# q and k of later head pairs turned by VectorE in 32x32 blocks, their remainders made by GpSimd

### Which function is being tuned?

```
B, H, S, D = 2, 8, 768, 64
q_bits = (einsum('bhsd,dk->bhsk', q, proj) > 0); k_bits the same of k     # 6 bits
mask = q_bucket[:, :, :, None] == k_bucket[:, :, None, :]
scores = where(mask, q @ k.T / sqrt(D), -1e9)
attn = softmax(scores)
attn_out = attn @ v
x = moe(attn_out as 1536 x 512)          # 8 experts, 512 -> 1024 -> 512
out = g(x @ w_in) @ w_out                # 512 -> 2048 -> 512
```

### Which lines change?

For pairs 1 to 7 TensorE no longer turns q and k. A tile is now q or k of one head (four per pair). Four DMAs load it, one per quadrant of 32 partitions, with the rows laid out so that turning each 32x32 block where it lies gives the whole turned tile; the runs are 1408 bytes. VectorE turns the tile from SBUF to SBUF into one buffer, `tile_t`. ScalarE rounds the whole tile out of it. GpSimd makes the remainder: for q it scales, subtracts and copies the high part, for k it subtracts. TensorE and VectorE then make the bits in eight chunks as before, at other points (`BITS_AT`). `tile_t` lies where the second buffer of `raw` lay in this stage, so expert 0's chunks are loaded into one buffer, after the tile's work of the pair. The preparation of pair 0 is as before.

```diff
-    POINTS = [(kind, i) for i in range(len(PREP)) for kind in ("turn", "bits")]
+    TILES = [(w, hh) for hh in range(2) for w in "qk"]
+    TURN_AT = {(0, 0): 0, (1, 1): 1, (2, 2): 2, (4, 0): 3}
+    ROUND_AT = {(0, 1): 0, (1, 2): 1, (3, 0): 2, (4, 1): 3}
+    BITS_AT = {(1, 0): 0, (1, 1): 1, (2, 1): 2, (2, 2): 3, (3, 2): 4, (4, 0): 5, (5, 0): 6, (5, 1): 7}
...
+            def load_tile(m, r):
+                w, hh = TILES[r]
+                rows = head_rows({"q": q, "k": k}[w], m, hh).rearrange("(a i) (t d) -> i a t d", a=Q, d=D)
+                run = T * D - P // Q
+                for g in range(Q):
+                    part = slice(g * (P // Q), (g + 1) * (P // Q))
+                    src = rows.rearrange("i a t d -> i a (t d)")[:, :, g % 2 * (P // Q):g % 2 * (P // Q) + run]
+                    sp.dma_start(quad_in[w][part, :, 0:run], src).then_inc(tile_loaded[w], 16)
...
             def refill(n, par, first, qk):
 
                 if not first:
-                    sp.wait_ge(split_done, n)
-                load_first_raw(n + 1, 1 - par)
-                if not first:
                     sp.wait_ge(pv_done, n * T)
                     load_v(n + 1, 1 - par)
-                if qk:
-                    for hh in range(2):
-                        sp.wait_ge(chunk_turned, (n + 1) * NP + (hh + 1) * (NP // 2))
-                        load_qk(n + 2, hh, q_in, k_in, qk_loaded)
+                for r in range(NTILES):
+                    if r >= 2 and not qk:
+                        break
+                    sp.wait_ge(tile_turned, n * NTILES + r + 1)
+                    load_tile(n + 1 + r // 2, (r + 2) % NTILES)
+                sp.wait_ge(split_done, n + 1)
+                load_first_raw(n + 1)
...
+            def tiles(n, half, par, first, last):
+                if not last:
+                    if isinstance(n, int) and n == 0:
+                        pool.wait_ge(turn_w_ready, 4)
+                    else:
+                        pool.wait_ge(split_done, n)
+                    for r, (w, hh) in enumerate(TILES):
+                        pool.wait_ge(tile_hi, n * NTILES + r + 1)
+                        if w == "q":
+                            lo = qs[64:128, 1 - par, hh, :]
+                            pool.tensor_tensor(tile_t[64:128, :], tile_t[64:128, :], qscale[64:128, :].to_broadcast([64, S]),
+                                               ALU.mult).then_inc(tile_scaled, 1)
+                            pool.wait_ge(tile_scaled, n * (NTILES // 2) + hh + 1)
+                            pool.tensor_tensor(lo, tile_t[64:128, :], lo.bitcast(F), ALU.subtract).then_inc(tile_split, 1)
+                            pool.wait_ge(tile_split, n * NTILES + r + 1)
+                            copy_q(1 - par, hh, slice(0, S)).then_inc(qm_copied, 2)
+                        else:
+                            pool.tensor_tensor(km[0:64, 1 - par, hh, :], tile_t[0:64, :], kh[0:64, 1 - par, hh, :].bitcast(F),
+                                               ALU.subtract).then_inc(tile_split, 1)
+                            pool.wait_ge(tile_split, n * NTILES + r + 1)
+                first_split(n)
...
+            for loaded in tile_loaded.values():
+                pool.wait_ge(loaded, 16 * Q)
             for half, (src, g) in enumerate(expert_halves(0)):
                 cast_hi(0, src, g, half * (CHUNKS // 2))
-            pairs(pool, copies)
+            pool.wait_ge(qscale_set, 1)
+            pairs(pool, tiles)
...
+            def round_tile(n, mpar, r):
+                w, hh = TILES[r]
+                act.wait_ge(tile_turned, n * NTILES + r + 1)
+                act.activation((qs if w == "q" else kh)[:, mpar, hh, :], tile_t[:], ACT.Copy,
+                               scale=QSCALE if w == "q" else 1.0).then_inc(tile_hi, 1)
...
             def bits(m, mpar, i):
...
-                pe.wait_ge(chunk_split, m * NP + i + 1)
+                if isinstance(m, int) and m == 0:
+                    pe.wait_ge(chunk_split, i + 1)
+                else:
+                    pe.wait_ge(tile_split, (m - 1) * NTILES + i // 2 + 1)
+                    pe.wait_ge(chunk_done, m * NP + i)
...
+            def turn_tile(n, r):
+                w, hh = TILES[r]
+                dve.wait_ge(tile_loaded[w], (n * 2 + hh) * (16 * Q) + 16 * Q)
+                if not (isinstance(n, int) and n * NTILES + r == 0):
+                    dve.wait_ge(tile_split, n * NTILES + r)
+                dve.transpose(tile_t[:].rearrange("p (t a j) -> p t a j", t=T, a=Q),
+                              quad_in[w][:].rearrange("p a (t d) -> p t a d", d=D)[:, :, :, 0:P // Q]).then_inc(tile_turned, 1)
```

More of the change, by code:

```diff
@@ L74, in fused_kernel @@
     raw = at("raw", 128 * KB, [P, RING, CH], F)
+    tile_t = at("tile_t", 132 * KB, [P, S], F)
     lg = at("lg", 136 * KB, [P, NT, 2 * E], F)
@@ L79, in fused_kernel @@
     o = 168 * KB
-    q_in = at("q_in", o, [P, 2, T, 2 * D], F)
-    k_in = at("k_in", o + 6 * KB, [P, 2, T, 2 * D], F)
+    quad_in = {"q": at("q_in", o, [P, Q, T * D], F), "k": at("k_in", o + 6 * KB, [P, Q, T * D], F)}
     v_in = at("v_in", o + 12 * KB, [P, 2, 2, T * D], F)
@@ L124, in fused_kernel @@
     nought = small("nought", [P, 1], F)
+    qscale = small("qscale", [P, 1], F)
     one_eps = small("one_eps", [P, 1], F)
@@ L200, in fused_kernel @@
     consts = sem("consts")
+    qscale_set = sem("qscale_set")
     zeroed = sem("zeroed")
@@ L203, in fused_kernel @@
     qk0_loaded = {x: sem(f"{x}0_loaded") for x in ("qA", "kA", "qB", "kB")}
-    qk_loaded = {x: sem(f"{x}_loaded") for x in ("qA", "kA", "qB", "kB")}
+    tile_loaded = {x: sem(f"{x}_loaded") for x in "qk"}
+    tile_turned = sem("tile_turned")
+    tile_hi = sem("tile_hi")
+    tile_scaled = sem("tile_scaled")
+    tile_split = sem("tile_split")
     v_loaded = [sem("v_loaded0"), sem("v_loaded1")]
@@ L231, in fused_kernel @@
     route_const = sem("route_const")
+    first_loaded = sem("first_loaded")
     raw_loaded = [sem("raw_loaded0"), sem("raw_loaded1")]
@@ L337, in fused_kernel @@
     HALF = S // 2
-    POINTS = [(kind, i) for i in range(len(PREP)) for kind in ("turn", "bits")]
-    def points(t, pt):
-        i = 3 * t + pt
-        return POINTS[i:i + 1]
+    TILES = [(w, hh) for hh in range(2) for w in "qk"]
+    TURN_AT = {(0, 0): 0, (1, 1): 1, (2, 2): 2, (4, 0): 3}
+    ROUND_AT = {(0, 1): 0, (1, 2): 1, (3, 0): 2, (4, 1): 3}
+    BITS_AT = {(1, 0): 0, (1, 1): 1, (2, 1): 2, (2, 2): 3, (3, 2): 4, (4, 0): 5, (5, 0): 6, (5, 1): 7}
+    NTILES = len(TILES)
     FIRST_PREP = [("turn", 0), ("turn", 1), ("turn", 2), ("turn", 3), ("bits", 0), ("bits", 1), ("turn", 4), ("turn", 5),
@@ L420, in _ @@
                     sp.dma_start(pjf[:], proj.rearrange("(a d) n -> a d n", a=1).to_broadcast([2, D, NB])).then_inc(proj_loaded, 16)
-            for hh in range(2):
-                load_qk(1, hh, q_in, k_in, qk_loaded)
+            def load_tile(m, r):
[6 more added lines that the diff above has]
+                    sp.dma_start(quad_in[w][part, :, 0:run], src).then_inc(tile_loaded[w], 16)
+            for r in range(2):
+                load_tile(1, r)
             load_v(0, 0)
@@ L430, in load_raw, with load_first_raw @@
                 sp.dma_start(dst, src).then_inc(raw_loaded[par], 16)
-            def load_first_raw(n, par):
+            def load_first_raw(n):
                 for half, src in enumerate((ds1(w1_first, n // 2, n % 2), ds1(w2_first, n))):
-                    sp.dma_start(raw[:, par, half * DM:half * DM + DM], src).then_inc(raw_loaded[par], 16)
-            load_first_raw(0, 0)
+                    sp.dma_start(raw[:, 0, half * DM:half * DM + DM], src).then_inc(first_loaded, 16)
+            load_first_raw(0)
             for bb in range(B):
@@ L466, in _ @@
             refill(PAIRS - 2, 0, False, False)
+            sp.wait_ge(split_done, CHUNKS)
             def stream(e, chunk):
@@ L491, in _ @@
             pool.memset(nought[:], 0.0).then_inc(consts, 1)
+            pool.memset(qscale[:], QSCALE).then_inc(qscale_set, 1)
             pool.wait_ge(consts, 3)
@@ L547, in expert_halves @@
                         (w2[bass.ds(e, 1)].rearrange("a (c p) d -> (a p) c d", p=P), DM))
-            def first_split(n, par):
-                pool.wait_ge(raw_loaded[par], n // 2 * 32 + 32)
-                pool.tensor_tensor(of_first_chunk(1, n), raw[:, par, :].rearrange("p (s n) -> p s n", s=2),
-                                   of_first_chunk(0, n).bitcast(F), ALU.subtract).then_inc(split_done, 1)
-            def copies(n, half, par, first, last):
-                if not (first and par == 1):
-                    if isinstance(n, int) and n == 0:
[L559 to L569, removed]
@@ L571, in _, with first_split @@
-            copies(-1, -1, 1, True, False)
+            def first_split(n):
+                if isinstance(n, int) and n == 0:
+                    for part in range(4):
+                        pool.wait_ge(hi_loaded[part], 16)
```

(70 more changed lines are left out.)

### What did one profiled run look like?

The page is one execution under the profiler, slowest core; times in us unless marked ns, Lnnn a source line. Parts: engine busy times, 40 slices in busy tenths (PEclk is TensorE's granted clock), DMA queues, the critical chain, the costliest instruction groups (busy, mean ns, idle before and its releaser), DMA issues.

```text
span 1001.1 us, 17998 instructions
## 1 busy us (share of the span) xinstructions
PE 935.4 (93%) x5673; PEld 805.0 (80%) x5674; DVE 592.9 (59%) x1257; ACT 500.7 (50%) x914; POOL 402.9 (40%) x344
## 2 busy tenths in 40 slices
PE   6999999999991899999999999998489999999998
PEld 5788888888871688888888888887379999999997
DVE  6888888888876223222222232221299877878775
ACT  3677777777660222222222222221277777777775
POOL 4401120110243446645563635520577655463222
PEclk9999999999996899999999999999599999999999
DMA  9762423323133867778886768733621110110000
GB/s 203 208 178 55 99 49 81 71 52 87 43 117 128 272 204 246 258 235 246 266 266 207 250 186 275 258 122 105 199 82 50 38 54 22 52 34 9 33 1 31
DMA packets 115476, 134.45 MB, mean 134 GB/s; under 512 B 57186, under 2 KB 75106, under 8 KB 114914
## 3 DMA queue, kind: packets, MB, share of 16 engines
q1 hardware_dynamic: 73778, 63.01, 21.7%
q0 software_dynamic: 19328, 54.53, 17.1%
q10 hardware_dynamic: 22320, 16.26, 5.6%
HBM read 114.12 MB, written 19.66 MB: 134 GB/s over the span
## 4 chain that ended last, share of the span: by engine, by line
PE 81%; DVE 9%; ACT 3%; issue 3%; DMA 1%; POOL 1%; ACTq 0%; another core or an unknown queue 0%; SPq 0%; DVEq 0%; POOLq 0%
PE ps_s L1068 17%; PE ps_o L1093 17%; PE ps_s L1136 13%; PE ps_t L1122 6%; PE ps_t L947 4%; PE ps_o L960 4%; PE ps_s L1122 4%; PE ps_m L1122 3%; PE ps_s L1079 3%; PE ps_s L938 3%; DVE mx L1216 2%; PE ps_s L939 2%; PE ps_m L913 2%; DVE den L1228 1%; PE ps_o L972 1%
## 5 line engine op out<-in xcount | busy, mean ns | idle before, releaser
L534 POOL TENSOR_TENSOR w_r<-raw,w_r 128x1024 f32 (+1 forms) x72 | 171.9, 2403 | 111.9 <-DMA raw<-in_moe_w 48.9
L1068 PE MATMUL ps_s<-w_r,xT 128*128 x744 | 179.6, 398 | 17.0 <-DVE xT L1428 17.0
L1093 PE MATMUL ps_o<-w_r,hT 128*128 x744 | 175.6, 392 | 2.6 <-DVE hT L1432 2.6
L1068 PEld LDWEIGHTS ps_s<-w_r,xT 128*128 128x128 f32 x744 | 139.2, 190 | 45.3 <-issue 17.3
L1093 PEld LDWEIGHTS ps_o<-w_r,hT 128*128 128x128 f32 x744 | 140.8, 189 | 32.1 <-issue 2.8
L1136 PE MATMUL ps_s<-w_r,g_r 128*128 128x512 f32 x576 | 144.0, 395 | 3.8 <-DVE g_r L1514 3.8
L1438 DVE COPY y_sb<-ps_o 128x512 f32<-128x512 f32 x31 | 21.4, 691 | 211.6 <-PE ps_o L1093 211.6
L1136 PEld LDWEIGHTS ps_s<-w_r,g_r 128*128 128x128 f32 x576 | 106.6, 188 | 24.0 <-issue 3.7
L793 ACT ACTIVATE hT<-ps_s 128x1024 fp32r<-128x1024 f32 x31 | 31.8, 1027 | 160.2 <-DVE y_sb L1438 105.8
L654 POOL TENSOR_TENSOR m<-q,g_r 128x384 f32<-128x384 f32 x64 | 65.9, 1030 | 113.2 <-DVE g_r L1502 113.0
L713 ACT ACTIVATE prob<-ps_s,nb,sc 128x768 f32<-128x768 f32 x96 | 95.2, 992 | 23.3 <-DVE nb L1221 22.5
(11 more groups left out here) (241 smaller groups left out, 1504.7 us busy)
## 6 DMA issues: line engine op xcount, KB each, us to landing
w_r<-in_moe_w POOLq DMA_DIRECT2D x32, 1024.0 KB, 8.5
raw<-in_moe_w SPq DMA_DIRECT2D x56, 512.0 KB, 4.0
xg<-x_slots ACTq DMA_DIRECT2D x124, 64.0 KB, 3.1
y_slots<-y_sb ACTq DMA_DIRECT2D x31, 256.0 KB, 4.5
q_in<-in_q SPq DMA_DIRECT2D x16, 384.0 KB, 4.3
k_in<-in_k SPq DMA_DIRECT2D x16, 384.0 KB, 5.2
raw<-in_moe_w SPq DMA_DIRECT2D x16, 256.0 KB, 4.3
raw<-in_moe_w_in SPq DMA_DIRECT2D x8, 512.0 KB, 5.8
```

The costliest lines, as they stand in the source:

```text
L534: pool.tensor_tensor(of_chunk(buf, 1, n), raw[:, par, :], of_chunk(buf, 0, n).bitcast(F), ALU.subtract).then_inc(split_done, 1)
L1068: mm = pe.matmul(ps_s[0][:, o * 512:o * 512 + 512], xT[:, par, part, c * P:c * P + P], w_r[:, buf, wpart, col:col + 512], start=(c == 0 an ...
L1093: mm = pe.matmul(ps_o[:, :], hT[:, part, c * P:c * P + P], w_r[:, buf, wpart, col:col + DM], start=(c == 0 and part == 0 and wpart == 0), ...
```

### How fast was the old version?

| what | value |
|---|---|
| time, median of 3 | 998.99 us (998.33 to 999.6) |
| profiled execution, its own time | 1002.7 us |
| its span | 1001.1 us |
| TensorE busy | 935.4 us (93%) |
| VectorE busy | 592.9 us (59%) |
| ScalarE busy | 500.7 us (50%) |
| GpSimd busy | 402.9 us (40%) |
| mean granted TensorE clock | 0.974 |

### What was predicted before the run?

The prediction took TensorE to bound the attention stage, with VectorE's row maxima as partner. From 999 us it took 10 us for lighter TensorE work and added 3 us at the start: 992 us, between 983 and 1001.

### Did it help?

Run time went up by 1.9%.

| kernel | time, us | ratio to before |
|---|---|---|
| before | 998.66 (997.75 to 999.6) | |
| after | 1017.85 (1015.28 to 1020.24) | 1.0192 (95%: 1.0161 to 1.0222) |

The change makes the kernel 19 us slower. The span of the profiled execution is 1017.7 us against 1001.1 us; the profiled execution of the kernel before was itself 4 us above that kernel's median, so the two traces show less than the times do. The first matmul of the experts starts at 343.82 us in place of 327.55 us, 16.3 us later, so practically the whole difference of the spans lies in the attention.

The account below looks back on a forecast made before the run.

Parts of the forecast that it names:

- the price of GpSimd's part: Attention pairs: TensorE waits 0.5 to 0.7 us per q tile, start loses some 3 us, GpSimd's 13 us per pair free.
- The gain of TensorE: Seven attention pairs: 24 turning matmuls fewer each, 2.7 us per pair, 19 us at most; some 1.5 us per pair stay.
- VectorE's turn: Attention pairs, VectorE: four 128x768 turns at 1.0 us replace eight remainders of 0.55 us; 4 against 4.4 us, no relief.
- The way from turn to bits: Each q tile: turn 1.0, rounding 0.85, scaling and subtraction 3.3, together 5.2 us; the schedule gives 5.9 us or less.
- GpSimd "which it has free in total": Attention pairs: GpSimd, about 16% busy, takes two or three 64x768 operations per tile, 13 us per pair, as free time.
- The start: Pair 0: GpSimd issues weight DMAs from 24.78 to 28 us as the first remainder is wanted; loss some 3, perhaps 6 us.
- The forecast's way to the other side: Attention: both q tiles stall 2 us, VectorE's row maxima delayed, each pair 1 us longer; with the start 1009 us; slower 0.15.

### Why was the prediction wrong?

It foresaw 992 us and 7 us gained; 19 us were lost. The main cause of the slowdown is GpSimd, which got the remainders of q and k and with them a place in everybody's way: with the turns left on VectorE and only the remainders moved from GpSimd to VectorE, the kernel took 998.93 us, 19 us less than the changed kernel's 1017.85 us and as much as the kernel before.

The step that failed is the price of GpSimd's part: TensorE's and ScalarE's waits for it at 1.2 us per pair, a single loss of 3 us at the start, and its 13 us of work per pair as free. Those two losses make some 12 us. Measured by taking each away alone, GpSimd's part cost 31.7 us, in three pieces: 14.7 us by the waits at the q tiles, 8.8 us at the start, and 8.2 us, priced at nothing, by which GpSimd's operations hold up VectorE. That is 20 us more than priced, the most of the 26 us between forecast and outcome.

**The gain of TensorE.** The prediction took 2.7 us per pair off TensorE, 19 us at most in seven pairs, and expected 1.5 us per pair to remain. A saving is there, though a smaller one: with the three stalls removed by small edits (the first remainder ahead in GpSimd's queue, the bits of the q tiles one point later, the held addition in two halves) a pair took 33.21 us against 35.07 us, 1.9 us less, of which the edit to VectorE's addition alone brings 0.3 us in the kernel before, too. With the three edits the changed kernel took 985.72 us, 12.3 us less than the 998.03 us of the kernel before beside it, and not 19. This accounts for the rest of the 26 us. As changed, a pair took 36.96 us, 1.9 us more. So the steady state alone was wrong by 3.4 us per pair.

**VectorE's turn.** Estimated at 1.0 us from a turn of 128x512 (0.717 us), measured 0.97 us. VectorE's work per pair, without the hold told of below, is about even, 28.1 us against 29.0. This step was right.

**The way from turn to bits.** The prediction gave this way 5.2 us, saw that TensorE would come too early for both q tiles of a pair, and priced it at 0.5 to 0.7 us for each. That mechanism was right and its size wrong: moving those bits one point later, with nothing else changed, took the kernel from 1017.85 to 1003.19 us, 2.3 us per pair and 4.1 us in pair 0. The length of the work is not the error: turn 0.97, rounding 0.84, scaling 1.47 and subtraction 1.82 us make 5.1 us. The error is in the room that the schedule leaves, and it lies at one of the two tiles. At the first q tile, in pairs 1 to 6, TensorE had its other work done 5.0 to 5.5 us after the start of the turn and waited 0.5 us at most. At the second it was there after 4.3 to 4.6 us, the way took 6.0 to 6.1 us, because ScalarE, still busy with two operations of the attention, took up the turned tile 0.7 to 0.8 us late (0.4 us was forecast), and TensorE waited 1.5 to 1.8 us. From 60 to 240 us its waits sum to 9.0 us, 1.8 us per pair. The rest of the 2.3 us was not traced piece by piece. A likely part of it is what the others lose by that wait: all engines work in a fixed order, so it goes round. One place of the timeline after (start, length, engine, instruction, idle time and what ended it):

```profile
117.96 0.98 DVE L1240 STREAM_TRANSPOSE tile_t<-q_in 128x768 f32<-128x768 f32 x1
118.00 0.99 ACT L750 ACTIVATE prob<-ps_s,nb,sc 128x768 f32<-128x768 f32 x1 [0.46 <-DVE nb L1267]
...
118.99 0.80 ACT L743 ACTIVATE probT<-ps_t 128x768 f32<-128x768 f32 x1
...
119.68 0.84 ACT L783 ACTIVATE qs<-tile_t 128x768 fp32r<-128x768 f32 x1
...
120.60 1.47 POOL L592 TENSOR_TENSOR tile_t<-tile_t,qscale 64x768 f32<-64x768 f32 x1 [6.80 <-ACT qs L783]
...
122.14 1.81 POOL L595 TENSOR_TENSOR qs<-tile_t,qs 64x768 fp32r<-64x768 f32 x1
...
124.07 0.44 PE L962 MATMUL ps_m<-qs,pj 128*128 128x384 f32 x1 [1.50 <-POOL qs L595]
...
124.72 0.56 DVE L1251 TENSOR_SCALAR qm<-ps_m 32x384 fp32r<-32x384 f32 x1 [1.22 <-PE ps_m L963]
...
125.38 0.81 ACT L743 ACTIVATE probT<-ps_t 128x768 f32<-128x768 f32 x1 [0.76 <-PE ps_t L987]
```

TensorE stands 1.50 us for GpSimd's subtraction, VectorE 1.22 us for TensorE's bits, and ScalarE 0.76 us for the turn that comes behind them.

**GpSimd "which it has free in total".** This is the step that left a whole term out. The prediction counted 13 us of work per pair (3 us of it copies that were there before) as free, because GpSimd was busy only 16% of the time. But while GpSimd runs one of its long operations, a certain form of VectorE operation can't proceed. Two places of the timeline after, GpSimd's operation and VectorE's addition of 128x2 beside it:

```profile
130.46 2.39 POOL L573 TENSOR_TENSOR w_r<-raw,w_r 128x1024 f32 x1 [0.30 <-POOL km L599]
...
130.62 2.25 DVE L1274 TENSOR_SCALAR den<-rs 128x2 f32<-128x2 f32 x1
...
143.15 1.82 POOL L595 TENSOR_TENSOR qs<-tile_t,qs 64x768 fp32r<-64x768 f32 x1
143.19 1.81 DVE L1274 TENSOR_SCALAR den<-rs 128x2 f32<-128x2 f32 x1
```

GpSimd ends at 132.85 and 144.97 us, the additions at 132.87 and 145.00 us, though such an addition takes 0.17 us when undisturbed. From 60 to 240 us there are 29 of them, busy 22.5 us in all. VectorE so loses (22.5 - 29 x 0.169) us in 180 us, 3.6 us per pair, where the kernel before lost 1.0 us by the same count. With the addition made in two operations of 128x1, none longer than 155 ns from 60 to 240 us, the changed kernel took 1009.69 us, 8.2 us less; the same edit in the kernel before was worth no measurable time (997.07 us, ratio 0.9987, interval 0.9968 to 1.0005). The Trainium skill (Advanced Engine Details and Errata, VectorE Performance Modes) says that "the second Vector SBUF port is shared with GPSIMD", so that GpSimd's operations and those of VectorE in a mode with two ports block each other. It asks of such a mode that source and destination lie in SBUF and that their major dimension longer than one be even, or odd and of the same size in both, which the 128x2 addition meets; the 128x1 has no such dimension. The traces agree as far as VectorE's side goes: the 128x2 took up to 2.27 us, and of 55 additions of 128x1 that ran beside a GpSimd operation from 40 to 300 us none took more than 0.16 us. That the port is the reason is the skill's word; the runs show the form and the hold.

**The start.** The prediction foresaw a single loss of some 3 us, perhaps 6, because GpSimd would be issuing weight DMAs just when the first q tile wants its remainder. The place and the mechanism were right, the size was not: pair 0 grew by 10.3 us. Two terms of the queue were missing, and both stand in the trace of the kernel before, too, ahead of the DMA issue. GpSimd's timeline after, and TensorE's first instruction behind it:

```profile
24.76 0.66 POOL L614 TENSOR_TENSOR turn_w<-wgn,nought 64x64 f32<-64x64 f32 x2 [10.43 <-DMA ab<-in_moe_b]
25.50 1.04 POOL L617 TENSOR_TENSOR turn_w<-ident,nought 128x512 f32<-128x512 f32 x1
26.48 3.21 POOL L560 DMA_DIRECT2D w_r<-in_moe_w  x4
29.75 1.46 POOL L592 TENSOR_TENSOR tile_t<-tile_t,qscale 64x768 f32<-64x768 f32 x1
31.30 1.79 POOL L595 TENSOR_TENSOR qs<-tile_t,qs 64x768 fp32r<-64x768 f32 x1
33.14 0.29 PEld L962 LDWEIGHTS ps_m<-qs,pj 128*128 128x128 f32 x1 [10.18 <-POOL qs L595]
```

ScalarE had rounded the tile at 19.9 us. GpSimd first waited until 24.8 us for small loads that this tile does not need (4.9 us), then prepared `turn_w` for 1.7 us, and issued DMAs for 3.2 us, the one term that was seen. Only then it made the remainder, 3.3 us, which the prediction had in the way from turn to bits. TensorE stood still for 9.9 us. Its granted clock then was 0.50 from 33 to 38 us, the lower of the two levels (1.2 GHz), behind that idle stretch, where the kernel before had 1.00 in the same stretch. With that one remainder put ahead of the queue, pair 0 took 35.9 us and the kernel 1009.05 us.

The three are separate: with all three edits the changed kernel took 985.72 us, 32.1 us less than as changed, where the single ones sum to 31.7 us. The forecast's way to the other side, both q tiles stalled by 2 us and VectorE's maxima late, 1009 us, named the right actors. It failed by 1 us per pair where 1.9 us were lost, by counting the start at its small size, and by leaving the hold on VectorE out.

What stays open is what takes up the other part of the 2.7 us per pair where the three stalls are gone.

### What carries over to other kernels?

An engine that is mostly idle is not free: ask when its result is wanted (the depth of its queue at that moment, the other waits ahead in it) and what its long operations hold up on its neighbours. Work that leaves the bounding engine shows as gain only if the helper's result is there before that engine comes for it, at every such point: count the time between the two in the schedule, point by point. Here moving four points of a table by one place each was worth 14.7 us, twice the gain that had been forecast. A tiny operation whose mean is several times its minimum is a place to look first: compare its end with the end of what runs on the other engine.

### What did the runs show of the hardware?

- The hold lasts to the end of the running GpSimd operation, not to some turn of a port. From 40 to 300 us of the changed kernel 24 of 43 additions of 128x2 took over 0.2 us, up to 2.27 us, and each ended 0.02 to 0.04 us behind a GpSimd operation beside it. GpSimd's operations themselves did not get longer: its subtraction for q took 1.80 to 1.86 us there, and 1.80 to 1.84 us in the kernel with additions of 128x1. Operations of 128x1 (0.13 to 0.22 us) and the reciprocal of 128x2 (0.17 us) were not held, nor was VectorE's block turn of 128x768 from SBUF to SBUF (in the kernel with the three edits, from 60 to 240 us, 10 of 21 ran beside a GpSimd operation, and none took more than 0.98 us).
- VectorE's operations with two SBUF inputs are held as well. In the kernel whose remainders VectorE makes, one started at 212.96 us, while GpSimd copied from 211.95 to 213.41 us, and took 1.27 us where it takes 0.955 us undisturbed: its end, 214.23 us, lies 0.82 us behind GpSimd's end. Four more in that kernel that met such a copy ended 0.82 us behind it. The Trainium skill (GPSIMD Engine Reference, Key points) names two kinds of VectorE operations as contending for the SBUF interfaces that it shares with GpSimd, those in a mode with two ports and those with two SBUF inputs. The traces agree for the second kind. These are the rows of that operation and of the copy from 60 to 240 us (min/median/max ns):

```profile
L580 POOL TENSOR_TENSOR qm<-qs,nought x10: 1458/1459/1460, 71.2 to 229.8; 64x768 fp32r<-64x768 f32 x10
L1240 DVE SCALAR_TENSOR_TENSOR qs<-tile_t,qs x10: 954/955/1270, 72.4 to 232.0; 64x768 fp32r<-64x768 f32 x10
```
